# The output product of batch 1 by seven products of halves, with quarters of the result added and stored apart

### What is the reference?

```python
def _moe2_ref(x, w_in, w_spatial, b_spatial, w_out):     # x: 2 x 768 x 512, float32
    h = np.maximum(x @ w_in, 0.0)
    d_ff = h.shape[-1]                                    # 1024
    u, v = (h[..., :d_ff // 2], h[..., d_ff // 2:])
    mu = np.mean(v, axis=-1, keepdims=True)
    var = np.mean((v - mu) ** 2, axis=-1, keepdims=True)
    v_n = (v - mu) / np.sqrt(var + 1e-06)
    v_s = np.einsum('ts,bsd->btd', w_spatial, v_n) + b_spatial[None, :, None]
    gated = u * v_s
    return (gated @ w_out).astype(np.float32)             # (768 x 512) @ (512 x 512) for each batch
```

### What was edited?

The gated matrix of batch 1 (768 x 512) is taken as 2 x 2 blocks of 384 x 256, and `w_out` as 2 x 2 blocks of 256 x 256. Seven products of blocks take the place of eight: 21 groups (`o_pass`) of 6 matmuls with 256 columns. GpSimd makes four sums of gated blocks (`o_s`), VectorE four sums of weight blocks (`o_t`) from blocks loaded again; ScalarE rounds all eight and VectorE takes their rests, `gt_lo` of batch 1 in another order among them. The three products that several quarters of the result need are accumulated on banks 4 to 6, and ScalarE copies the bank to SBUF at each of the three states. The other four products go over banks 7, 0, 1, 2, 3 in turn, and VectorE adds each to the copied quarters. Stores of batch 1 go by quarters or by rows of two quarters, one of them from ScalarE's queue. Batch 0 is computed as before.

```diff
--- before.py
+++ after.py
@@ -101,7 +101,24 @@
 F2_T_SUMS, F2_T_SPLITS = (1, 3, 2, 4), (2, 4, 3, 1)
 EDGE_STEPS = 2 * TAPS + 4
 
-AGAIN_A, AGAIN_B = 16, 16 + 32
+
+AGAIN_A, AGAIN_B, AGAIN_O = 16, 16 + 32, 16 + 32 + 32
+
+
+
+OW = DM // 2
+OH = NT // 2
+OK = KH // 2
+O_PASSES = tuple((what, i) for what in ("A11B11", "S2T2", "S3T3", "S1T1", "S4B22", "A22T4", "A12B21") for i in range(OH))
+O_COPIES = (tuple((what, i) for what in ("c11", "c12") for i in range(OH))
+            + tuple((what, i) for i in range(OH) for what in ("c22", "c21")))
+O_ADDED = (tuple((what, i) for i in range(OH) for what in ("c22", "c12"))
+           + tuple((what, i) for what in ("c12 R", "c21", "c11") for i in range(OH)))
+O_X_BANKS, O_BANKS = (4, 5, 6), (7, 0, 1, 2, 3)
+O_SUMS = O_SPLITS = (1, 3, 2, 4)
+
+GT_ROUNDED = tuple((0, n) for n in range(2 * KH)) + tuple((1, k) for k in (0, 1, 4, 5, 6, 7))
+GT_RESTS = GT_ROUNDED[:2 * KH] + tuple((1, k) for k in (0, 1, 5, 7, 4, 6))
 SH = NT // 2
 DH = DM // 2
 IH = KH // 2
@@ -119,7 +136,7 @@
 ALL_DMAS = 17
 BATCH_STEPS = UNITS * 15
 
-RESULTS = (16 * (B * NT // 2), 16 * (B * NT // 2 + 1))
+RESULTS = (16 * (NT // 2 + (NT + OH + 1) // 2), 16 * (NT // 2 + (NT + OH) // 2))
 
 
 def build_program(nc, q, k0, k1, v0, v1, n_keys, weights, conv_w, b_spatial, out):
@@ -261,6 +278,25 @@
         assert 4 * t_size + 2 * s_size <= 4 * KD * C * 4
         t1 = [put("t1_a", [P, C], F32, "w1", KH * S * 4 + 4 * t_size), put("t1_b", [P, C], F32, "stage", 2 * s_size)]
         assert KH * S * 4 + 4 * t_size + C * 4 <= NW1 * WCH * 8 and 2 * s_size + C * 4 <= 2 * WCH * 4
+
...
+
+        o_size = OK * C * 4
+        o_s_home = {1: ("c1", 0), 2: ("c1", 2 * o_size), 4: ("c1", 4 * o_size)}
+        o_s_raw_sb = {n: put(f"o_s{n}_raw", [P, OK, C], F32, *home) for n, home in o_s_home.items()}
+        o_s_lo = {n: put(f"o_s{n}_lo", [P, OK, C], F32R, *home) for n, home in o_s_home.items()}
+        o_s_hi = {n: put(f"o_s{n}_hi", [P, OK, C], F32R, home[0], home[1] + o_size) for n, home in o_s_home.items()}
+        o_s_raw_sb[3] = gt_raw[1][:, 0:OK, C:S]
+        o_s_lo[3], o_s_hi[3] = gt_lo[1][:, 0:OK, C:S], gt_hi[:, 1, 0:OK, C:S]
+        assert 6 * o_size <= NT * S * 4
+        o_t_size = OK * OW * 4
+        o_t_home = {1: t_home[2], 2: (t_home[2][0], t_home[2][1] + 2 * o_t_size), 3: t_home[4],
+                    4: (t_home[4][0], t_home[4][1] + 2 * o_t_size)}
+        o_t_raw_sb = {n: put(f"o_t{n}_raw", [P, OK, OW], F32, *o_t_home[n]) for n in o_t_home}
+        o_t_lo = {n: put(f"o_t{n}_lo", [P, OK, OW], F32R, *o_t_home[n]) for n in o_t_home}
+        o_t_hi = {n: put(f"o_t{n}_hi", [P, OK, OW], F32R, o_t_home[n][0], o_t_home[n][1] + o_t_size) for n in o_t_home}
+        assert 4 * o_t_size <= 2 * t_size
+
+        results = put("results", [P, NT, DM], F32, "c0")
@@ -642,12 +682,6 @@
         def head_no(b, hp, t, h):
             return 2 * NT * HP * b + 2 * NT * hp + 2 * t + h
 
-
-        def result_parts(i):
-            if i < B * NT - 1:
-                return [(slice(0, DM), i % 4)]
-            return [(slice(0, DM // 2), i % 4), (slice(DM // 2, DM), (i + 1) % 4)]
-
         def spatial_cols(s, c):
             at_col = (c * NT + s) * C
             return slice(at_col, at_col + C)
@@ -683,6 +717,32 @@
             what, i = BLOCKS[k]
             a, c = int(what[1]) - 1, int(what[2]) - 1
             return a * IH + i, slice(c * C, (c + 1) * C)
+
+
+        def gt_block(a, k):
+            return gt_raw[1][:, k * OK:(k + 1) * OK, a * C:(a + 1) * C]
+
+        def o_passed(what, i):
+            return NT + O_PASSES.index((what, i)) + 1
+
+        def o_copy_no(what, i):
+            return O_COPIES.index((what, i)) + 1
+
+        def o_add_no(what, i):
+            return O_ADDED.index((what, i)) + 1
+
+
+        def o_turn(name, i):
+            return OH * "ZRVY".index(name) + i
+
+        def o_bank(name, i):
+            bank = O_X_BANKS[i] if name == "X" else O_BANKS[o_turn(name, i) % len(O_BANKS)]
+            return banks[bank][:, 0:OW]
+
+
+        def result_part(what, i):
+            a, c = int(what[1]) - 1, int(what[2]) - 1
+            return results[:, a * OH + i, c * OW:(c + 1) * OW]
 
         assert B == 2, "steps that reach into the other batch name it"
         block = ctx.enter_context(nc.Block())
@@ -769,11 +829,27 @@
                 sp.dma_start(t_raw_sb[n][:, 0:split], weights[AFTER_WI + chunk, :, at_col:WCH]).then_inc(again_in[name], 16)
                 sp.dma_start(t_raw_sb[n][:, split:SH * C], weights[AFTER_WI + chunk + 1, :, 0:SH * C - split]
                              ).then_inc(again_in[name], 16)
-            for i in range(B * NT):
-                b, j = divmod(i, NT)
-                for n, (cols, _) in enumerate(result_parts(i)):
-                    sp.wait_ge(left_o, i + n + 1)
-                    sp.dma_start(out[b, j * P:(j + 1) * P, cols], out_sb[:, i % 2, cols]).then_inc(stored[i % 2], 16)
+
+            for name, k, half, n in (("21", 1, 0, 4), ("12", 0, 1, 3), ("11", 0, 0, 1), ("22", 1, 1, 2)):
+                sp.wait_ge(mix_done, passed("A22T4" if n > 2 else "S2T2", IH - 1))
+                for d in range(OK):
+                    chunk, at_col = divmod(SP0 + (k * OK + d) * DM + half * OW, WCH)
+                    sp.dma_start(o_t_raw_sb[n][:, d, :], weights[AFTER_WI + chunk, :, at_col:at_col + OW]
+                                 ).then_inc(again_in[name], 16)
+            for j in range(NT):
+                sp.wait_ge(left_o, j + 1)
+                sp.dma_start(out[0, j * P:(j + 1) * P, :], out_sb[:, j % 2, :]).then_inc(stored[j % 2], 16)
+
+            for i in range(OH):
+                sp.wait_ge(o_added, o_add_no("c12 R", i))
+                sp.dma_start(out[1, i * P:(i + 1) * P, OW:DM], result_part("c12", i)).then_inc(stored[i % 2], 16)
+            for i in range(OH):
+                sp.wait_ge(o_added, o_add_no("c21", i))
+                sp.dma_start(out[1, (OH + i) * P:(OH + i + 1) * P, :], results[:, OH + i, :]
+                             ).then_inc(stored[(OH + i) % 2], 16)
+            for i in (0, 2):
+                sp.wait_ge(o_added, o_add_no("c11", i))
+                sp.dma_start(out[1, i * P:(i + 1) * P, 0:OW], result_part("c11", i)).then_inc(stored[(2 * OH + i) % 2], 16)
             sp.wait_ge(stored[0], RESULTS[0])
             sp.wait_ge(stored[1], RESULTS[1])
 
@@ -912,6 +988,18 @@
                 nc.gpsimd.tensor_tensor(gt_raw[1][:, m, cols], gt_raw[1][:, m, cols], u_sb[:, 1, m, cols], ALU.mult
                                         ).then_inc(gated, 1)
 
+
+            pool.wait_ge(gated, B * 2 * KH)
+            pool.wait_ge(mix_done, passed("S3T3", IH - 1))
+            s1, s2, s3, s4 = (o_s_raw_sb[n][:] for n in range(1, 5))
+            nc.gpsimd.tensor_tensor(s1, gt_block(1, 0), gt_block(1, 1), ALU.add).then_inc(o_s_raw, 1)
+            pool.wait_ge(o_s_raw, 1)
+            nc.gpsimd.tensor_tensor(s3, gt_block(0, 0), gt_block(1, 0), ALU.subtract).then_inc(o_s_raw, 1)
+            pool.wait_ge(o_s_raw, 2)
+            nc.gpsimd.tensor_tensor(s2, s1, gt_block(0, 0), ALU.subtract).then_inc(o_s_raw, 1)
+            pool.wait_ge(o_s_raw, 3)
+            nc.gpsimd.tensor_tensor(s4, gt_block(0, 1), s2, ALU.subtract).then_inc(o_s_raw, 1)
+
             def general():
                 pool.sem_inc(gen_g_lo_in, HR)
                 nc.gpsimd.iota(rel_all[:], [[-1, S]], base=0, channel_multiplier=1, **iota).then_inc(all_consts, 1)
@@ -1069,12 +1157,25 @@
                 act.wait_ge(t_raw, T_SUMS.index(n) + 1)
                 nc.scalar.copy(t_hi_sb[n][:], t_raw_sb[n][:]).then_inc(t_hi_in, 1)
 
-            def copy_out(i):
-                if i >= 2:
-                    act.wait_ge(stored[i % 2], 16 * (i // 2))
-                for n, (cols, bank) in enumerate(result_parts(i)):
-                    act.wait_ge(o_done, i + n + 1)
-                    nc.scalar.copy(out_sb[:, i % 2, cols], banks[bank][:, cols]).then_inc(left_o, 1)
+            def round_o_s(n):
+                act.wait_ge(o_s_raw, O_SUMS.index(n) + 1)
+                nc.scalar.copy(o_s_hi[n][:], o_s_raw_sb[n][:]).then_inc(o_s_hi_in, 1)
+
+            def round_o_t(n):
+                act.wait_ge(o_t_raw, O_SUMS.index(n) + 1)
+                nc.scalar.copy(o_t_hi[n][:], o_t_raw_sb[n][:]).then_inc(o_t_hi_in, 1)
+
+
+            def copy_out(j):
+                if j >= 2:
+                    act.wait_ge(stored[j % 2], 16 * (j // 2))
+                act.wait_ge(o_done, j + 1)
+                nc.scalar.copy(out_sb[:, j % 2, :], banks[j % 4][:]).then_inc(left_o, 1)
+
+
+            def copy_x(what, done, i):
+                act.wait_ge(o_done, o_passed(done, i))
+                nc.scalar.copy(result_part(what, i), o_bank("X", i)).then_inc(o_copied, 1)
 
             act.wait_ge(consts, 7)
             nc.scalar.activation(spare[:], minus_half[:], ACT.Exp, bias=minus_half[:], scale=-1.0)
@@ -1219,11 +1320,37 @@
             act.wait_ge(mix_done, 2 * KH)
```

(219 more changed lines are left out.)

### Where does the old version spend its time?

The page is one execution under the profiler, slowest core; times in us unless marked ns, Lnnn a source line. Parts: engine busy times, 40 slices in busy tenths (PEclk is TensorE's granted clock), DMA queues, the critical chain, the costliest instruction groups (busy, mean ns, idle before and its releaser), DMA issues.

```text
span 351.6 us, 7512 instructions
## 1 busy us (share of the span) xinstructions
PE 345.0 (98%) x2848; PEld 313.9 (89%) x2849; DVE 263.8 (75%) x618; ACT 201.1 (57%) x491; POOL 124.4 (35%) x191
## 2 busy tenths in 40 slices
PE   7999999999999999999999999999999999999996
PEld 3558988999989999999989999998899999998885
DVE  6996898777887498899769999956875899974000
ACT  4987677777767489796465456443755117214222
POOL 4888898444554101200034000002464660234000
PEclk9999999999999999999999999999999999999999
DMA  7972333343314024210250000004344500001322
GB/s 220 395 256 69 100 111 94 97 160 119 114 45 168 2 74 135 92 62 0 51 191 0 0 3 0 0 2 164 98 142 150 182 1 2 1 0 62 117 93 94
DMA packets 14473, 32.22 MB, mean 92 GB/s; under 512 B 1760, under 2 KB 4832, under 8 KB 14432
## 3 DMA queue, kind: packets, MB, share of 16 engines
q1 hardware_dynamic: 14144, 31.56, 26.6%
q10 hardware_dynamic: 288, 0.13, 0.2%
HBM read 28.54 MB, written 3.15 MB: 90 GB/s over the span
## 4 chain that ended last, share of the span: by engine, by line
PE 86%; DVE 6%; POOL 5%; issue 1%; DMA 1%; ACT 1%; DVEq 0%; ACTq 0%
PE bank L2102 16%; PE bank L2104 16%; PE bank L2103 16%; PE bank L2058 16%; PE bank L2141 6%; PE bank L2037 4%; PE bank L2013 4%; PE bank L2262 3%; PE bank L2139 2%; POOL p_sb L821 2%; PE bank L1967 2%; DVE p_sb L1395 2%; POOL w_lo L838 1%; DMA counts<-in_n_keys 1%; DVE denom L1404 1%
## 5 line engine op out<-in xcount | busy, mean ns | idle before, releaser
L2058 PE MATMUL bank<-xT,w_hi 128*128 128x384 f32 x256 | 69.6, 345 | 0.0
L821 POOL TENSOR_SCALAR p_sb<-p_sb,denom 128x256 f32<-128x256 f32 (+1 forms) x96 | 48.1, 516 | 35.6 <-DVE denom L1406 35.6
L968 ACT ACTIVATE p_sb<-p_sb,row_min 128x256 f32<-128x256 f32 (+1 forms) x96 | 46.3, 487 | 14.9 <-DVE row_min L1395 14.9
L2058 PEld LDWEIGHTS bank<-xT,w_hi 128*128 128x128 f32 x256 | 45.7, 188 | 0.6 <-issue 0.3
L2058 PE MATMUL bank<-xT,w_lo 128*128 128x384 f32 x128 | 44.0, 344 | 0.0
L1436 DVE SCALAR_TENSOR_TENSOR c_sb<-h_sb,conv_sb,c_sb 128x382 f32<-128x382 f32 (+2 forms) x56 | 37.3, 667 | 2.0
L842 POOL TENSOR_SCALAR rstd<-mean_var 128x1 f32<-128x1 f32 x12 | 4.5, 379 | 96.8 <-DVE mean_var L1559 96.8
L1395 DVE CUSTOM_DVE_ANT_0 p_sb<-bank,table 128x256 f32<-128x256 f32 (+1 forms) x96 | 33.0, 398 | 4.8 <-PE bank L1967 4.7
L2013 PE MATMUL bank<-ident,p_sb 128*128 128x128 f32 x176 | 29.2, 281 | 0.8 <-POOL p_sb L821 0.6
L976 ACT COPY pt_sb<-bank 128x512 f32<-128x512 f32 (+1 forms) x44 | 24.0, 544 | 8.5 <-PE bank L2013 8.0
L1062 ACT CAST gt_hi<-gt_raw 128x384 fp32r<-128x384 f32 x16 | 8.2, 514 | 35.8 <-DVE gt_raw L1582 19.4
(11 more groups left out here) (213 smaller groups left out, 944.7 us busy)
## 6 DMA issues: line engine op xcount, KB each, us to landing
stage<-in_weights SPq DMA_DIRECT2D x17, 512.0 KB, 3.4
v_sb<-in_v SPq DMA_DIRECT2D x8, 390.0 KB, 3.6
k_sb<-in_k SPq DMA_DIRECT2D x8, 384.0 KB, 4.1
out_dram<-out_sb SPq DMA_DIRECT2D x11, 256.0 KB, 2.0
q_sb<-in_q SPq DMA_DIRECT2D x13, 192.0 KB, 2.4
v_sb<-in_v SPq DMA_DIRECT2D x6, 260.0 KB, 4.4
f_s_raw<-in_weights SPq DMA_DIRECT2D x3, 512.0 KB, 6.0
k_sb<-in_k SPq DMA_DIRECT2D x5, 256.0 KB, 3.8
```

The lines of the kernel that those rows point to most:

```text
L821: nc.gpsimd.tensor_scalar(probs_h, probs_h, denom[:, u % SLOTS, h:h + 1], 1.0, ALU.mult, ALU.mult).then_inc(scaled, 1)
L968: nc.scalar.activation(p_sb[:, u % SLOTS, h, 0:n], p_sb[:, u % SLOTS, h, 0:n], ACT.Exp, bias=row_min[:, u % SLOTS, h:h + 1], scale=-1.0, a ...
L2058: last = nc.tensor.matmul(h_bank(j)[:, 0:C], w, x, start=r == 0, stop=r == F1_GROUP - 1)
```

### What were the times without the change?

| | |
|---|---|
| time, median of 3 | 353.55 us (353.4 to 353.95) |
| the profiled execution: its own time, its span | 353.42 us, 351.6 us |
| TensorE matmuls busy | 345.0 us (98%) |
| TensorE weight loads busy | 313.9 us (89%) |
| VectorE busy | 263.8 us (75%) |
| ScalarE busy | 201.1 us (57%) |
| GpSimd busy | 124.4 us (35%) |
| granted TensorE clock | full in all 40 slices |

### Faster or slower?

New time over old: 0.9978, so close to no change.

| | before | after |
|---|---|---|
| time, median of 14 runs each | 353.57 us (353.21 to 353.95) | 352.87 us (352.47 to 353.06) |
| ratio, 95% interval | | 0.9978 (0.997 to 0.9986) |
| span of the profiled execution | 351.6 us | 350.7 us |

The kernel is 0.70 us faster, or 0.2%. The prediction said 351.65 us, 1.9 us faster, with a range that ended at 352.7.

A forecast was written before the change was run, and what follows sets the result against it. The prediction took TensorE to bound the changed stage, with only the last copy and store after it: 353.55 - 2.0 (fewer matmuls) + 0.1 (longer tail) = 351.65 us, range 351.1 to 352.7.

The forecast's parts named there:

- TensorE bounds the stage, and narrow matmuls cost nothing extra: Batch 1's output stage: TensorE always busy, half width costs half the time; 16.8 us becomes 14.8, removing 2.0 us.
- The sums would be ready: Before batch 1's products: GpSimd's four sums take about 9.1 us, to 329.2, and VectorE's splits follow in time for TensorE.
- The feared outcome: GpSimd's sums take half as long again, TensorE stands for 2.9 us, time about 354.5 us; slower was given 0.05.
- the slack: Before TensorE's fourth pass of batch 1: S2 ready at about 332.1, needed at 333.8, so 1.7 us to spare.
- The addition in place of the last copy: At the kernel's end: a 256-column VectorE addition of about 0.4 us replaces a copy of 0.37 us.
- The tail grows by 0.1 us: After the last matmul: the copy-to-addition swap and batch 1's packed stores together add only 0.1 us.

### Why was the prediction right in its way and wrong in its size?

The main cause of the outcome: the seven products take 1.93 us less of TensorE than the eight did, and 1.27 us are lost behind the last matmul. There two chains end the kernel side by side, and both grew. One is the way of an engine out of its program: it reads a flag, branches over the code of a path that is not used, and drains; the last eviction moved from ScalarE to VectorE, whose way out is longer and now comes last. The other is the last store, which lands 1.1 us slower, as two of its 16 shares come late beside the instruction fetches of the engines that leave. 1.93 - 1.27 = 0.66 us, and the medians, 353.57 and 352.87 us, differ by 0.70. (The two profiled spans differ by 0.94, as batch 1 happened to begin 0.28 us earlier in the one after.)

- **TensorE bounds the stage, and narrow matmuls cost nothing extra: right.** The prediction gave 14.8 us for the 126 matmuls of 256 columns at 0.117 us, in place of 16.8. They took 14.9 us, at the full clock, with no step from one to the next above 0.124 us. The last matmul starts at 346.19 us in place of 348.40.
- **The sums would be ready: right in the outcome, in part by luck.** GpSimd's four sums took 2.2 us each as reckoned and ended at 327.9 in place of 329.2, since its gating ended 1.2 us sooner than in the kernel before. The feared outcome, with sums half as long again and 354.5 us, did not come. But the prediction let VectorE's rests of these sums wait for the last sum alone. They waited for VectorE, which was at the rests of the weight sums until 329.0, as three of them took 2.2 to 2.3 us each beside GpSimd, and at two rests of gated tiles behind them, and began 2.0 us after the last sum. The rest of S2, the sum that TensorE needs first, was done at 332.5 and taken up at 333.55: the slack was 1.0 us, not 1.7.
- **The addition in place of the last copy: right.** 0.42 us against 0.37.
- **The tail grows by 0.1 us: wrong, and this is the step that failed.** It grew by 1.27 us, from 2.90 to 4.17 us between the start of the last eviction and the end. The prediction took the tail as one chain, copy and store, and priced the swap of the copy and a little for crowded stores. It had no term for the exit. ScalarE had its flag early, branched as its last copy began and drained 2.58 us later, which ended the kernel before almost together with the store (351.30 and 351.22 us). VectorE had been out since 324.87. After the change VectorE branches 0.89 us after its last addition starts, as it must read the flag first, and then takes 2.98 us to drain, at 350.38 of 350.67 us. From the last eviction's start to the last engine's drain that is 3.88 us in place of 2.59. On the store's side SyncE drained 2.51 us after the last eviction's start before, and 3.60 after.
- **That the exit counts was shown on the kernel before:** with nothing changed but a wait that keeps VectorE in its program until the last copy, the kernel took 355.09 us in place of 353.4.
- **That it is not the exit alone:** on a chip where the kernel before took 353.4 us, the changed kernel would take 352.6 (an estimate, by its ratio of 0.9978). There, with the flag read ahead of the additions, it took 352.43 us and the store was last; with 768 KB of stores left out it took 352.78 and VectorE was last; with both, 351.81. Neither cut alone is clear of the noise, and every run with both lies below every run with one: either cut alone leaves the other chain standing.
- **Why the store is slower.** From issue to landing it takes 3.0 us in place of 1.9. With TensorE, ScalarE and VectorE held in the program until it has landed, the same store, behind the same crowd of stores, took 1.7 us in a single run. So the fetches are needed for the delay. Those of two engines are not enough for it: TensorE and ScalarE fetched beside the last stores of the kernel before too, where the store ahead of the last took 2.7 us, with the last still to come, and the last 1.9. After the change the last three stores follow each other every 0.70 us, a fetch of 16 KB runs beside them until 348.06 us, and 14 of the last store's 16 shares have landed by 348.64 and the last at 349.92. With the 768 KB ahead left out it took 2.5 and 2.4 us in two profiles. What part the crowd, the 0.70 us between stores and VectorE's own fetch each have is not settled, as each was seen in single profiles and the last two were not tried alone.

Of the exit, the Trainium skill, page "Runtime: NRT & Kernel Launch", section "Instruction fetch mechanics", says that a taken branch to a target outside the pages that are loaded forces a DMA fetch before execution can go on. The trace agrees: VectorE's branch record is 0.07 us long and its drain comes 2.98 us after it starts, TensorE's drain comes 4.20 us after the start of its own branch, and fetches of 8 KB and 16 KB stand in the DMA queues between. Of the store, the Trainium skill, page "DMA: Bandwidth & Descriptors", section "Queues, rings and completion order", says that one DMA engine takes turns between the queues it has work for, and that a completion count lands only after the earlier writes of that engine. By that, a store split over 16 engines waits for the one that is busy with a fetch. The late counts and the left-over packets, one queue's after the other's, agree with it, though no run here shows which engine a packet was on.

### What carries over to other kernels?

Where a program branches at its end, ask of each engine when it can start to leave, and price it from a branch and drain in the trace: an engine that did its last work long ago has an exit that no profile row of busy time shows, and giving it the last step puts that exit on the end. Read the flag ahead of the last work; here that was worth 0.3 us by the ratios, within the noise, while the slow store stood beside it, and 1.0 us with the 768 KB of stores left out. And a cut of 2 us in front of the tail is worth its face value only while the same engine and the same store end the kernel: compare the time from the last eviction's start to the end, before and after. For a store that lands late, look whether all 16 of its counts are late or a few.

### What did the runs show of the hardware that was not expected?

- From the branch at the end of the program to the drain it took 2.5 to 3.0 us on ScalarE, 2.9 to 3.1 us on VectorE where it ended late, 3.6 to 4.2 us on TensorE, but 0.16 us on SyncE and GpSimd.
- A 128 KB store landed in 1.7 us with no instruction fetch beside it, in 1.9 and 2.7 us beside the fetches of two engines (the last two of the kernel before), and in 2.3 to 3.5 us beside those of three (the last two of each kernel in which three engines left at the end). Where a store of the changed kernel took 3.0 us or more, 13 to 15 of its 16 shares had landed 0.5 us or more ahead of the last one.
- VectorE was much slower while GpSimd worked: three rests of 512 columns took 2.16, 2.33 and 2.33 us beside GpSimd's sums of 768 columns (2.2 us each), and each ended 0.54 to 0.55 us after one of these sums. The fourth took 0.68 us once GpSimd had ended. The Trainium skill, page "SBUF — State Buffer", section "Who interferes with whom", says that a VectorE instruction with two operands in SBUF contends with a GpSimd one that reads SBUF for a shared pair of ports, which the first to issue holds for its whole instruction; these rows agree. Here it fell into slack.
